# First batch's pairs on 128 partitions of four tokens, slot 0 split by GpSimd alone, other orders in SyncE's and VectorE's first lists

### Which function is being tuned?

```python
# q, k, v: (4, 8, 576, 64); g_norm: (64,)
kv = einsum('bhsd,bhse->bhde', k, v)
out = einsum('bhsd,bhde->bhse', q, kv)
out = out / sqrt(mean(out * out, -1, keepdims=True) + 1e-6) * g_norm
x = out.transpose(0, 2, 1, 3).reshape(2304, 512)
g = x @ w_gate                                   # (512, 1536)
x = (g * sigmoid(g) * (x @ w_val)) @ w_out       # (512, 1536), (1536, 512)
h = x @ w_in2                                    # (512, 2048)
out = (maximum(h, 0) + log1p(exp(-abs(h)))) @ w_out2   # (2048, 512)
```

### What does the change do?

The first batch's q, k and v lie on 128 partitions with four tokens each, where they lay on 96 with six. The last 64 tokens of all heads are loaded apart: k's and v's behind pair 0, q's behind slot 0 of the weights. GpSimd makes the high and low parts of slot 0, all three; ScalarE had made val's and out's high parts. SyncE's list brings slots 3, 5 and 7 forward. VectorE fills the blocks and normalizes before it makes x_lo. The idle products read the identity and come after each kv product too. Late work (tile 3, the root and norm of the late tiles, their transposes, the last 64 tokens' q) has other places.

```diff
-J0 = 6
-P0 = S // J0
-IDLE_PRODUCTS = (7, 3)
-HIGH_ORDER = [("val", 0), ("gate", 1), ("out", 0), ("val", 1), ("out", 1)]
-LOW_ORDER = [("gate", 0), ("val", 0), ("gate", 1), ("out", 0), ("val", 1), ("out", 1)]
+IDLE_PRODUCTS = (7, 2, 2)
 PARTS = ("gate", "val", "out")
+HIGH_ORDER = [(x, 1) for x in PARTS]
+LOW_ORDER = [(x, f) for f in range(2) for x in PARTS]
...
-    heads0 = [{n: first(f"{n}0_{t}", [P0, 2, J0, D]) for n in "qkv"} for t in range(KT)]
-    q_t0 = [first(f"q_t0_{t}", [P, S]) for t in range(KT)]
+    heads0 = [{n: first(f"{n}0_{t}", [P, 2, J, D]) for n in "qkv"} for t in range(KT)]
+    rest0 = {n: first(f"{n}_rest0", [REST, H, D]) for n in "qkv"}
+    q_t0 = first("q_t0", [P, KT, S])
...
+        def load_first_rest(src, to, loaded):
+            sp.dma_start(to[:, :, :], src[0, :, KROWS:S, :].rearrange("h p d -> p h d")).then_inc(loaded, 16)
...
         for t in range(KT):
             load_first(t)
+            if t == 0:
+                load_first_rest(k, rest0["k"], first_rest_loaded)
+                load_first_rest(v, rest0["v"], first_rest_loaded)
         load_step1(0)
+        load_first_rest(q, rest0["q"], first_q_rest_loaded)
         load_step1(1)
         sp.wait_ge(qt0_done, KT)
         load_step1(2)
+        load_step1(3)
         next_pair(1, 0)
         next_pair(1, 1)
-        load_step1(3)
+        load_step1(4)
+        load_step1(5)
         load_q_blocks(1, 0)
         load_q_blocks(1, 1)
-        load_step1(4)
+        load_step1(6)
         load_q_blocks(1, 2)
         load_q_blocks(1, 3)
-        load_step1(5)
-        load_step1(6)
+        load_step1(7)
         next_pair(1, 2)
         next_pair(1, 3)
-        for f in range(7, NF1):
+        for f in range(8, NF1):
             load_step1(f)
...
-        pool.wait_ge(part_loaded["gate", 0], 16)
-        nc.gpsimd.tensor_copy(part1(0, 0, "gate"), stage1[:, 0, 0:DM]).then_inc(w_hi_first, 1)
-        pool.wait_ge(w_hi_first, 1)
-        nc.gpsimd.tensor_tensor(part1(0, 1, "gate"), stage1[:, 0, 0:DM], part1(0, 0, "gate").bitcast(F32),
-                                ALU.subtract).then_inc(w_ready, 1)
-        for what, f in LOW_ORDER[1:]:
-            low_part(f, what)
+        for n, what in enumerate(PARTS):
+            raw = stage1[:, 0, part_at[what]:part_at[what] + DM]
+            pool.wait_ge(part_loaded[what, 0], 16)
+            nc.gpsimd.tensor_copy(part1(0, 0, what), raw).then_inc(w_hi_first, 1)
+            pool.wait_ge(w_hi_first, n + 1)
+            nc.gpsimd.tensor_tensor(part1(0, 1, what), raw, part1(0, 0, what).bitcast(F32),
+                                    ALU.subtract).then_inc(w_ready, 1)
+        for what in PARTS:
+            low_part(1, what)
...
         def idle_products(n):
             for _ in range(n):
-                nc.tensor.matmul(gate_ps[:, 0:P], kv_blocks[:, 0, :], kv_blocks[:, 1, :], start=True, stop=True)
+                nc.tensor.matmul(gate_ps[:, 0:P], ident[:, :], ident[:, :], start=True, stop=True)
...
         def first_kv_product(t):
             pe.wait_ge(first_kv_loaded[t], 32)
-            for j in range(J0):
+            for j in range(NT):
+                if t == 0 and j == J:
+                    pe.wait_ge(first_rest_loaded, 32)
                 for odd in range(2):
-                    last = nc.tensor.matmul(kv_ps[odd * D:(odd + 1) * D, t * D:(t + 1) * D],
-                                            heads0[t]["k"][:, odd, j, :], heads0[t]["v"][:, odd, j, :],
-                                            start=(j == 0), stop=(j == J0 - 1))
+                    l, r = [heads0[t][x][:, odd, j, :] if j < J else rest0[x][:, 2 * t + odd, :] for x in "kv"]
+                    last = nc.tensor.matmul(kv_ps[odd * D:(odd + 1) * D, t * D:(t + 1) * D], l, r,
+                                            start=(j == 0), stop=(j == J))
...
-        pe.wait_ge(zeros_ready, 3)
+        pe.wait_ge(const_ready, 1)
         idle_products(IDLE_PRODUCTS[0])
-        pe.wait_ge(const_ready, 1)
         first_transpose_q(0)
         idle_products(IDLE_PRODUCTS[1])
         for t in range(KT):
             first_kv_product(t)
+            idle_products(IDLE_PRODUCTS[2])
             first_q_times_kv(t)
...
-        for a in range(2):
-            first_copy_q(0, a)
+        first_copy_q(0)
         act.wait_ge(gain_loaded, 32)
         for t in range(KT - 1):
             first_square(t)
-            first_copy_q(t + 1, 0)
+            first_copy_q(t + 1)
             first_root(t)
-            first_copy_q(t + 1, 1)
             if t:
                 first_x_high(t - 1)
...
-        part_high(0, "val")
         nc.scalar.preload_act_table_set("silu_and_others")
         first_x_high(KT - 1)
         part_high(1, "gate")
-        part_high(0, "out")
         silu(0)
         part_high(1, "val")
+        first_copy_q_rest()
         part_high(1, "out")
...
         for t in range(KT):
-            if t >= 2:
-                first_x_low(t - 2)
             first_fill(t)
             if t:
                 first_normalize(t - 1)
+            if t >= 2:
+                first_x_low(t - 2)
             first_sum(t)
```

More of the change, by code:

```diff
@@ L154, in program @@
     assert first_at[0] <= 4 * NF1 * SLOT1
-    q_rows0 = [sb(f"q_rows0_{n}", [P0, J0, P], F32, over="k_0", shift=4 * n * J0 * P) for n in range(2)]
+    q_rows0 = [sb(f"q_rows0_{n}", [P, J, P], F32, over="k_0", shift=4 * n * J * P) for n in range(2)]
     tail = [4 * NF2 * SLOT2]
@@ L201, in program @@
     first_kv_loaded = [sem(f"first_kv_loaded{t}") for t in range(KT)]
+    first_rest_loaded = sem("first_rest_loaded")
+    first_q_rest_loaded = sem("first_q_rest_loaded")
     part_loaded = {(x, f): sem(f"{x}_loaded{f}") for f in range(2) for x in PARTS}
@@ L347, in load_first @@
                 sp.dma_start(heads0[t][n][:, :, :, :].rearrange("p h j d -> p h (j d)"),
-                             src[0, 2 * t:2 * t + 2, :, :].rearrange("h (p j) d -> p h (j d)", j=J0)
+                             src[0, 2 * t:2 * t + 2, 0:KROWS, :].rearrange("h (p j) d -> p h (j d)", j=J)
                              ).then_inc(first_q_loaded[t] if n == "q" else first_kv_loaded[t], 16)
+        def load_first_rest(src, to, loaded):
+            sp.dma_start(to[:, :, :], src[0, :, KROWS:S, :].rearrange("h p d -> p h d")).then_inc(loaded, 16)
         def next_pair(b, t):
@@ L501, in idle_products, with first_transpose_q_rest @@
             for _ in range(n):
-                nc.tensor.matmul(gate_ps[:, 0:P], kv_blocks[:, 0, :], kv_blocks[:, 1, :], start=True, stop=True)
+                nc.tensor.matmul(gate_ps[:, 0:P], ident[:, :], ident[:, :], start=True, stop=True)
         def first_transpose_q(t):
             pe.wait_ge(q_rows_ready, t + 1)
-            if t:
-                pe.wait_ge(qt0_ready, 2 * t)
-            for j in range(J0):
-                a, i = divmod(j, J0 // 2)
-                last = nc.tensor.transpose(qt_ps0[a][:, i * P0:(i + 1) * P0], q_rows0[t % 2][:, j, :],
-                                           ident[0:P0, 0:P0])
+            if t >= 2:
+                pe.wait_ge(qt0_ready, t - 1)
+            for j in range(J):
+                last = nc.tensor.transpose(qt_ps0[t % 2][:, j * P:(j + 1) * P], q_rows0[t % 2][:, j, :], ident[:, :])
+            last.then_inc(qt0_done, 1)
+        def first_transpose_q_rest():
+            pe.wait_ge(first_q_rest_loaded, 16)
+            pe.wait_ge(qt0_ready, KT)
+            for t in range(KT):
+                last = nc.tensor.transpose(qt_ps0[1][:, t * REST:(t + 1) * REST],
+                                           rest0["q"][:, 2 * t:2 * t + 2, :].rearrange("s h d -> s (h d)"),
+                                           ident[0:REST, 0:REST])
             last.then_inc(qt0_done, 1)
@@ L527, in first_q_times_kv @@
             pe.wait_ge(blocks_ready, 2 * t + 2)
-            pe.wait_ge(qt0_ready, 2 * t + 2)
+            pe.wait_ge(qt0_ready, t + 1)
             if t >= 2:
@@ L531, in first_q_times_kv @@
             for i in range(TT):
-                last = nc.tensor.matmul(o_ps0[t % 2][:, i * P:(i + 1) * P], q_t0[t][:, i * P:(i + 1) * P],
+                last = nc.tensor.matmul(o_ps0[t % 2][:, i * P:(i + 1) * P], q_t0[:, t, i * P:(i + 1) * P],
                                         kv_blocks[:, t, :], start=True, stop=True)
@@ L548, in late_q_times_kv @@
             for t in range(KT):
-                last = nc.tensor.matmul(ps[0:r, t * P:(t + 1) * P], q_t0[t][:, j * P:j * P + r], kv_blocks[:, t, :],
+                last = nc.tensor.matmul(ps[0:r, t * P:(t + 1) * P], q_t0[:, t, j * P:j * P + r], kv_blocks[:, t, :],
                                         start=True, stop=True)
@@ L598, in attention_after_gate @@
             if k == 1:
-                pe.wait_ge(blocks_ready, 2 * KT)
+                pe.wait_ge(qt0_ready, KT + 1)
                 late_q_times_kv(NT - 1)
+            if k == 3:
+                for j in range(LATE0, NT):
```

(29 more changed lines are left out.)

### Where does the old version spend its time?

How to read it: one execution, slowest core, us unless ns; L and a number is a source line. 1 busy time by engine, 2 the same in 40 slices (tenths; PEclk the granted TensorE clock), 3 DMA queues, 4 the chain that set the end, 5 groups by cost and what they waited for, 6 DMA issues and landing times.

```text
span 919.5 us, 13452 instructions
## 1 busy us (share of the span) xinstructions
PE 902.7 (98%) x5168; PEld 855.0 (93%) x5168; DVE 520.6 (57%) x1009; ACT 356.6 (39%) x620; POOL 79.4 (9%) x42
## 2 busy tenths in 40 slices
PE   7889999999999999999999999999999999999998
PEld 6779999999999999999999999998998998998997
DVE  2534652364236324123233787877878878878875
ACT  3443531244024301100332644544544644544543
POOL 2445300000000000000255000000000000000000
PEclk7999999999999999999999999999999999999999
DMA  9394362116201110000043100000000000000000
GB/s 221 109 204 132 108 132 72 26 35 138 64 24 35 41 52 1 1 1 1 24 138 115 46 1 1 34 0 0 34 0 0 34 0 0 34 0 0 35 1 34
DMA packets 78777, 44.38 MB, mean 48 GB/s; under 512 B 35088, under 2 KB 71312, under 8 KB 78736
## 3 DMA queue, kind: packets, MB, share of 16 engines
q1 hardware_dynamic: 78576, 43.79, 18.4%
q10 hardware_dynamic: 160, 0.00, 0.0%
HBM read 35.52 MB, written 8.26 MB: 48 GB/s over the span
## 4 chain that ended last, share of the span: by engine, by line
PE 93%; DMA 2%; ACT 1%; SPq 1%; POOL 1%; DVE 1%; issue 0%; POOLq 0%; DVEq 0%; ACTq 0%
PE bank L627 23%; PE bank L629 22%; PE bank L628 22%; PE bank L741 7%; PE bank L742 7%; PE bank L740 7%; PE bank L566 1%; DMA stage<-in_moe_w_out 1%; PE bank L559 1%; DMA v<-in_v 1%; POOL arena L474 1%; PE bank L532 1%; ACT arena L845 0%; SPq L385 0%; PE bank L520 0%
## 5 line engine op out<-in xcount | busy, mean ns | idle before, releaser
L627 PE MATMUL bank<-x_hi,arena 128*128 128x384 f32 x938 | 315.1, 336 | 3.1 <-POOL arena L474 3.1
L629 PE MATMUL bank<-x_hi,arena 128*128 128x384 f32 x938 | 314.5, 335 | 0.0
L628 PE MATMUL bank<-x_lo,arena 128*128 128x384 f32 x938 | 314.0, 335 | 0.0
L627 PEld LDWEIGHTS bank<-x_hi,arena 128*128 128x128 f32 x938 | 176.2, 188 | 8.0 <-POOL arena L474 3.7
L628 PEld LDWEIGHTS bank<-x_lo,arena 128*128 128x128 f32 x938 | 176.1, 188 | 3.8
L629 PEld LDWEIGHTS bank<-x_hi,arena 128*128 128x128 f32 x938 | 176.0, 188 | 0.0
L1080 DVE TENSOR_TENSOR act_a<-act_a,bank 128x384 f32<-128x384 f32 x72 | 39.8, 553 | 234.3 <-PE bank L629 224.6
L865 ACT ACTIVATE act_a<-bank 128x384 f32<-128x384 f32 x72 | 35.2, 490 | 227.3 <-PE bank L629 227.1
L885 ACT ACTIVATE act_a<-bank 128x384 f32<-128x384 f32 x96 | 47.3, 493 | 179.8 <-PE bank L629 179.8
L742 PE MATMUL bank<-arena,g_lo 128*128 128x512 f32 x288 | 113.8, 395 | 0.0
L741 PE MATMUL bank<-arena,g_hi 128*128 128x512 f32 x288 | 113.6, 394 | 0.0
(11 more groups left out here) (85 smaller groups left out, 851.1 us busy)
## 6 DMA issues: line engine op xcount, KB each, us to landing
stage<-in_moe_w_out SPq DMA_DIRECT2D x28, 256.0 KB, 3.4
out_dram<-out_stage SPq DMA_DIRECT2D x18, 256.0 KB, 2.0
stage<-in_moe_w_in SPq DMA_DIRECT2D x16, 256.0 KB, 2.6
xy<-in_q SPq DMA_DIRECT2D x48, 72.0 KB, 3.1
stage<-in_moe_w_gate SPq DMA_DIRECT2D x12, 256.0 KB, 3.4
stage<-in_moe_w_val SPq DMA_DIRECT2D x12, 256.0 KB, 3.9
k<-in_k SPq DMA_DIRECT2D x12, 256.0 KB, 2.9
v<-in_v SPq DMA_DIRECT2D x12, 256.0 KB, 3.1
```

Source lines behind the costliest of these rows:

```text
L627: nc.tensor.matmul(ps, hi, rhs_hi, start=first, stop=False)
L628: nc.tensor.matmul(ps, hi, rhs_lo, start=False, stop=False)
L629: return nc.tensor.matmul(ps, lo, rhs_hi, start=False, stop=last)
```

### How long did it take before?

| what | before |
|---|---|
| median of three runs | 920.92 us |
| profiled execution, time | 921.95 us |
| its span | 919.5 us |
| TensorE busy (matmul) | 902.7 us, 98% |
| VectorE / ScalarE / GpSimd busy | 520.6 / 356.6 / 79.4 us |
| chain that ended last | PE 93%, DMA 2%, ACT, SPq, POOL, DVE 1% each |
| TensorE busy in 8 to 16 us | 6.57 of 8.00 us, granted clock 0.52 |
| in 16 to 24 us | 5.86 of 8.00 us, clock 0.84 |
| in 24 to 32 us | 7.19 of 8.00 us, clock 0.79 |
| in 32 to 40 us | 7.87 of 8.00 us, clock 1.00 |
| in 40 to 48 us | 6.14 of 8.00 us, clock 1.00 |
| in 48 to 60 us | 8.87 of 12.00 us, clock 1.00 |
| in 60 to 80 us | 20.00 of 20.00 us, clock 1.00 |

### Did it help?

Run time went down by 0.83%.

The changed kernel took 912.92 us (median of five runs, 912.39 to 914.56), the kernel before 921.21 us in the same session (918.14 to 922.76). The ratio is 0.9917 with a 95% interval of 0.9896 to 0.9938: 8.3 us less. The profiled execution of after took 914.56 us, its span is 912.7 us.

What follows compares the result with a forecast made beforehand. TensorE is busy all the time from about 60 us, so only the start can gain. 920.9 - 4.5 (weights' waits) - 1.0 (first attention) + 0.5 (new short wait) = 915.9; it said 915.7 us, range 911.5 to 919.8.

Steps and rivals of the forecast that it cites:

- The weights' waits: In the start, TensorE's two waits for GpSimd's low parts of the weights, 3.1 and 1.4 us, should go: 4.5 us.
- slot 2 some 9 us earlier: Weight loads in the start: GpSimd, making slot 0 alone, ends near 25.6 us, so slot 2 is issued some 9 us earlier.
- SyncE's new list: Weight loads in the start: slot 3 comes before the pairs of the next batch, some 6 us earlier.
- The first attention: First batch: savings in copies, order and kv products, less small packets and added idle products, taken as 1 us net.
- a copy and two kv products saved for each pair: First batch: one copy of q per pair replaces two of about 0.68 us; each pair has two kv products fewer.
- VectorE's new order: First batch: VectorE fills the blocks before it makes x_lo, a gain with no size of its own.
- a loss by small packets: First batch: the first kv product waits for the rest of k and v in small packets, an estimated 1 us.
- The new short wait: After the start's gains: slots 4 and 5, q's blocks and second pairs may be wanted before transfers bring them; 0.5 us lost.
- The way to the other side: First batch and step 6: small packets delay every pair 2 us, second pairs come 5 us late; near 923 us; slower: 0.07.

Runs made afterwards that it cites:

- the fastest kernel: The changed kernel with the late tiles' roots, norms and transposes back at the steps of the kernel before: 907.54 us, before 921.14.
- the weights' side alone: The kernel before with GpSimd making all of slot 0 and SyncE's list with slots 3, 5 and 7 brought forward: 916.01 us, before 922.50.

### Why the prediction came true, and which of its terms were off

Main cause of the outcome. The 8.3 us are two gains of about 6 us each, which together are worth some 14, less one loss of about 5. Against a kernel before of 921 to 922 us, GpSimd's making of slot 0 alone gave 915.95 us (6.0 us less). The new attention alone, with the late tiles' roots moved ahead of a load in ScalarE's list, gave 915.6 us (5.5 us less). Both together, with the late tiles' roots, norms and transposes where they were, gave 907.5 us against 921.1, 13.6 us less. That is 2.1 us more than the two alone; each of these figures is uncertain by some 2 us, so this may be chance. The new place of the roots costs 5.1 us: with nothing else moved than the roots ahead of slot 4's high part, the changed kernel took 907.8 us instead of 912.9.

The weights' waits, forecast at 4.5 us. Right in mechanism and nearly in size. The prediction said that slot 2 was loaded late because GpSimd waited for ScalarE's high parts, and that two waits of TensorE, 3.1 and 1.4 us, would go. It forecast slot 2 some 9 us earlier; GpSimd's edit alone brought 8.4 us (26.09 instead of 34.47 us), the whole change 12.7 us (21.74 us), since the first attention ends earlier too. Both waits are gone. The edit brought 6.0 us on the median. The profile before shows 5.0 us of idle TensorE from 40 to 56 us (the two waits, and 0.4 us for ScalarE's silu), all of it gone with the edit; the further 1 us is within the noise. The prediction gave SyncE's new list a share; beside GpSimd's edit it has none that can be seen. With GpSimd's edit alone the kernel is as fast as with both (915.95 and 916.01 us), and with the old list in the changed kernel with the roots moved it is 907.6 us against 907.8. The list alone, on the kernel before, took 1.8 us. The Trainium skill, "GPSIMD Engine Reference", section "Engine selection", has it that one-input work on GpSimd runs about at line rate and two-input work about half as fast as on VectorE. The former agrees as far as this trace can show it, the high part of 128x512 taking 0.61 us on GpSimd and 0.62 us on ScalarE. For the latter the nearest pair is GpSimd's subtraction of 128x512, 1.28 us, and VectorE's of 128x384, 0.58 us, from which 512 columns are an estimated 0.78 us; so GpSimd takes about 1.6 times as long.

The first attention, forecast at 1 us net. This is a term that was mis-sized, because its largest part was not in it. It counted a copy and two kv products saved for each pair and VectorE's new order, and a loss by small packets. VectorE's product that ends step 0 of the first layer came at 25.99 instead of 33.39 us, 7.4 us earlier. The clock is half of it: before, the pairs ran for the most part at a granted clock of 0.50, which the table of the profile before shows (0.52 in 8 to 16 us) and which the prediction did not use. With the change's idle products as the only edit (two more behind each kv product, all reading the identity), the kernel before ran there at the upper level, reached that product at 29.89 us and took 917.6 us, 4.4 us less. The other 3.9 us are the rest of the attention's side: the layout with its single copy and fewer products, tile 3's new place and VectorE's order. Of these only the last was run apart, at about 0.9 us and within the noise. The forecast loss for the small packets did not show; the sign was rather the other. The first kv product begins at 6.68 instead of 8.18 us, and though its last part waits 0.6 us for the rest of v, the blocks are filled 1.4 us earlier, at 8.44 us. In all nine profiles with the new layout the fill begins between 8.26 and 9.43 us, in the five with the old one between 9.10 and 9.96 us (three of these five with the product at the lower clock). Small packets did not slow the transfers down as a whole: in 8 to 12 us the packets were smaller than before (1.41 MB in 1462 packets, against 0.97 MB in 685), and the rate was 352 instead of 243 GB/s. Whether that comes from loading 128 partitions where there were 96, and how much the smaller loads per pair add, was not tried apart.

The new short wait, forecast at 0.5 us. A wait did come, but another and a dearer one. The prediction looked for it in the loads of slots 4 and 5, q's blocks and the second pairs; TensorE waits for none of these. It waited 3.4 us for the normalized late tiles. Their roots had their sums at 34.3 us but stood in ScalarE's list behind slot 4's high part, and so behind a load that landed at 41.8 us. After the wait TensorE ran at a granted clock of 0.50 until 53.3 us, and 17 matmuls took 0.32 us from start to start instead of 0.17, another 2.5 us. That the low clock came with this wait is shown: in every profile with the wait it is there, and with the roots moved ahead of the load both are gone. That any wait of this length does it is not: the kernel before waited 3.1 us for weights and stayed at 1.00. The diff moved the roots behind the load, and the prediction passed over "late work has other places". With the roots ahead of that load the time is 907.8 us, with the late tiles' roots, norms and transposes at their old steps 907.5.

So the forecast of 5.2 us (its terms give 5.0; the other 0.2 has no reason) stands against 8.3 measured, inside the range but only 1.4 us from its edge, and with three terms off that partly cancel: 6.4 us too little for the attention (7.4 against 1), 1.5 us too little for the weights (6.0 against 4.5), 4.6 us too little for what is given back (5.1 against 0.5). That the sum came out within the range is in part luck: without the misplaced roots, the same forecast would have stood against 13.6 us or more, outside it. The way to the other side, small packets that hold up every pair by 2 us and second pairs that come 5 us late, did not come.

### To carry to other kernels

- In an engine's list, work that is ready must not stand behind an instruction that waits for a transfer. Ask of each moved instruction what the one ahead of it waits for, not only what it waits for itself; here that was worth 5 us: 3.4 us of waiting, and most of the rest through the lower clock behind it.
- Where a profile shows TensorE at half clock in a latency-bound stretch, price it first: a few matmuls of no use between dependent steps gave 4.4 us on the kernel before, in time in which TensorE waited anyhow. On the new layout they gave 0.7 us, within the noise, so try them anew after each change.
- A late load is mended at what frees its buffer. Once that was early, the order of the list behind it made no difference (915.95 and 916.01 us).

### What did the runs show of the hardware that was not expected?

The clock of the same kernel differs from execution to execution. Twelve runs of the kernel before with SyncE's list alone gave 915.9 to 924.7 us; the one with a granted clock of 0.998 over the span is the 915.9, and eight with 0.992 or 0.993 lie between 919.8 and 920.5. The profile is of the first of these, and in it the clock held through the first pairs and fell later:

```profile
12.00:16.00 4.00, 3.00 (x51) 2.48 (x46) 1.75 (x5) 2.76 (x7) 0.93 (x2) 1.00 1.11 262
16.00:20.00 4.00, 2.73 (x15) 2.52 (x15) 2.27 (x6) 1.09 (x3) 1.68 (x3) 0.71 1.17 279
```

So a comparison of single executions of such a kernel can be off by 4 us, as much as half of this change. The mean granted clock doesn't tell for certain which kind of execution it was: the kernel before took 918.5 and 923.2 us in two runs of one session, both recorded with 0.998. In the fastest kernel, with the idle products and without the late wait, all five runs had 0.999 or more, and the spread was 0.7 us (907.08 to 907.76).

In one profile, that of the weights' side alone, the granted clock reads 1.00 throughout the pairs, while the same 24 matmuls of a kv product take 1.55 us, as they do at 0.50 elsewhere:

```profile
8.08 1.55 PE L523 MATMUL bank<-v,k 96*64 96x64 f32 x24 [0.78 <-DMA v<-in_v]
```

There the durations are to be trusted, not the column: this run took 916.1 us, like the other runs of that kernel, which are recorded with 0.992 or 0.993.
